# A linear-attention and two-MLP kernel: attention matmuls packed per head, decays referred to the chunk's end

**Profiler page.** The page is one execution under the profiler, slowest core; times in us unless marked ns, Lnnn a source line. Parts: engine busy times, 40 slices in busy tenths (PEclk is TensorE's granted clock), DMA queues, the critical chain, the costliest instruction groups (busy, mean ns, idle before and its releaser), DMA issues.

```text
span 1035.1 us, 16390 instructions
## 1 busy us (share of the span) xinstructions
PE 976.8 (94%) x5682; PEld 930.4 (90%) x5682; DVE 689.9 (67%) x989; ACT 443.1 (43%) x862; POOL 371.6 (36%) x317
## 2 busy tenths in 40 slices
PE   3678889999999999999999999999999999999996
PEld 2457778999989999899999999999999999999996
DVE  7869989989889889799889566333433343333332
ACT  2225545455454454454554675332323333333332
POOL 6635556666567666666656430000000000000000
PEclk9669999999999999999999999999999999999998
DMA  5234322121121321221212442010101010100000
GB/s 178 102 109 128 128 64 75 52 84 54 51 88 61 101 78 53 66 74 51 86 52 66 149 127 79 1 47 1 47 1 46 0 46 0 46 12 34 24 1 26
DMA packets 16941, 64.21 MB, mean 62 GB/s; under 512 B 2144, under 2 KB 2144, under 8 KB 16864
## 3 DMA queue, kind: packets, MB, share of 16 engines
q1 hardware_dynamic: 16864, 63.24, 18.3%
HBM read 51.44 MB, written 9.44 MB: 59 GB/s over the span
## 4 chain that ended last, share of the span: by engine, by line
PE 85%; DVE 7%; issue 4%; POOL 1%; DMA 1%; ACT 1%; DVEq 0%; SPq 0%; ACTq 0%; POOLq 0%
PE acc L897 37%; PE hid L886 36%; PE att L849 4%; PE att L865 3%; PE att L860 3%; PE att L874 2%; DVE decay L660 1%; DVE w_lo L739 1%; DVE g_lo L751 1%; PE att L830 1%; DVE act_c L784 1%; DVE decay L629 1%; DVE state L728 0%; PE att L836 0%; PE att L837 0%
## 5 line engine op out<-in xcount | busy, mean ns | idle before, releaser
L886 PE MATMUL hid<-x_hl,w_hi 128*128 128x384 f32 x1536 | 391.4, 335 | 8.1 <-DMA x_hl<-x_last 5.0
L886 PEld LDWEIGHTS hid<-x_hl,w_hi 128*128 128x128 f32 x1536 | 278.1, 188 | 9.2 <-DMA x_hl<-x_last 5.3
L897 PE MATMUL acc<-g_hi,w_hi 128*128 128x384 f32 x768 | 268.5, 350 | 8.4 <-DVE g_lo L751 5.9
L886 PE MATMUL hid<-x_hl,w_lo 128*128 128x384 f32 x768 | 257.4, 335 | 0.0
L897 PE MATMUL acc<-g_hi,w_lo 128*128 128x384 f32 x768 | 257.1, 335 | 0.0
L897 PE MATMUL acc<-g_lo,w_hi 128*128 128x384 f32 x768 | 256.9, 335 | 0.0
L788 DVE TENSOR_TENSOR act_r<-hid,act_r 128x384 f32<-128x384 f32 x128 | 71.4, 558 | 244.8 <-ACT act_r L576 244.8
L476 POOL TENSOR_TENSOR act_r<-act_r,act_c 128x384 f32<-128x384 f32 x128 | 142.1, 1110 | 151.7 <-ACT act_c L582 150.3
L576 ACT ACTIVATE act_r<-hid 128x384 f32<-128x384 f32 x128 | 63.0, 492 | 259.5 <-PE hid L886 259.5
L751 DVE TENSOR_TENSOR g_lo<-act_r,g_hi 128x384 fp32r<-128x384 f32 x256 | 164.7, 643 | 3.8 <-ACT g_hi L556 3.1
L897 PEld LDWEIGHTS acc<-g_hi,w_hi 128*128 128x128 f32 x768 | 144.2, 188 | 19.0 <-DVE g_lo L751 9.3
(11 more groups left out here) (70 smaller groups left out, 924.5 us busy)
## 6 DMA issues: line engine op xcount, KB each, us to landing
rkw<-in_rkw SPq DMA_DIRECT2D x25, 770.0 KB, 4.9
vv<-in_v SPq DMA_DIRECT2D x26, 512.0 KB, 3.6
stage<-in_weights SPq DMA_DIRECT2D x32, 384.0 KB, 3.1
x_scratch<-acc_out SPq DMA_DIRECT2D x8, 576.0 KB, 3.0
rkw<-x_scratch SPq DMA_DIRECT2D x8, 576.0 KB, 4.0
out<-acc_out SPq DMA_DIRECT2D x8, 576.0 KB, 3.1
x_hl<-x_last SPq DMA_DIRECT2D x16, 144.0 KB, 3.7
rkw<-in_rkw SPq DMA_DIRECT2D x1, 512.0 KB, 3.6
```

The costliest lines, as they stand in the source:

```text
L886: last = nc.tensor.matmul(h_ps[f % 2][:, 0:N], w, x[:, kc, part, :], start=kc == 0 and n == 0, stop=kc == KC - 1 and n == 2)
L897: last = nc.tensor.matmul(acc_ps[m][:, 0:N], w, g[:, f % WR, :], start=f == 0 and n == 0, stop=f == FS - 1 and n == 2)
```

**Timings so far.**

- median of 3 executions: 1035.61 us (1034.04 to 1036.46)
- the profiled execution: span: 1035.1 us
- PE (TensorE matmuls) busy: 976.8 us (94%), 5682 instructions
- DVE (VectorE) busy: 689.9 us (67%), 989 instructions
- ACT (ScalarE) busy: 443.1 us (43%), 862 instructions
- POOL (GpSimd) busy: 371.6 us (36%), 317 instructions
- 0 to 60 us (first tile's attention): PE busy: 42.0 us of 60
- 60 to 130 us: PE, DVE busy: 57.1, 64.6 us of 70
- 200 to 270 us: PE, DVE busy: 69.9, 62.4 us of 70
- 700 to 1035 us (second MLP): PE busy: 325.9 us of 335

**Reference program.**

```python
for t in range(S):
    kt, vt, rt, wt = (k[:, :, t], v[:, :, t], r[:, :, t], w[:, :, t])
    cur = np.einsum('bhd,bhe->bhde', u[None] * kt, vt)
    y[:, :, t] = np.einsum('bhd,bhde->bhe', rt, state + cur)
    state = wt[:, :, :, None] * state + np.einsum('bhd,bhe->bhde', kt, vt)
# x = y, heads side by side, (3072, 384)
h = x @ w_in;  g = where(h >= 1, h, where(h <= -1, 0, (h + 1)**2 / 4));  x = g @ w_out
h = x @ w_in2; g = h * sigmoid(1.702 * h);                               out = g @ w_out2
```

**Patch.** Scores: before, four matmuls of 128x128 stationary keys by 256 columns of queries spread block-diagonally (`r_bd`, copied by ScalarE); now eight matmuls, each on one head's 64 rows, by 128 columns, the two heads of a pair into two PSUM banks. The state update: before, four matmuls of 128 by 128 columns, of which the diagonal blocks were read; now eight of a 64-column stationary by 64 columns. The output: the same matmuls, but all four of the state first and then the eight of the scores. Tasks AA0 and AA1 become one AA (the mask on VectorE is still two instructions of 128x512).

Decays: before, a clamp, a forward scan, a comparison with the unclamped decays and a reciprocal of all 128x512 elements in two halves. Now a backward scan gives for each step the product of the decays behind it in the chunk (the factor of the keys), a reciprocal of 4 elements a partition seeds a forward scan (the factor of the queries), and the state is kept multiplied by the next chunk's total. The check of the decays becomes two sums of squares on ScalarE, added up on GpSimd; the check of the result becomes one addition on GpSimd instead of two operations.

```diff
-TASKS = 6
+TASKS = 5
-TK, DG, AA0, AA1, YY, UU = range(TASKS)
+TK, DG, AA, YY, UU = range(TASKS)
+BANK = {TK: 0, DG: 1, YY: 1, UU: 2}
+AA_BANKS = (2, 0)
 # GpSimd
-    check_decays(t, c)                     # good *= same            (128x512 bf16)
-    nc.gpsimd.tensor_tensor(finite, x_new, x_new, ALU.subtract)
-    nc.gpsimd.tensor_tensor(good, good, finite, ALU.add)
+    nc.gpsimd.tensor_tensor(range_sum, range_sum, range_new, ALU.add)      # 128x2
+    nc.gpsimd.tensor_tensor(x_sum, x_sum, x_new, ALU.add)                  # 128x512
 # ScalarE
-    def spread(t, c):
-        for hh in range(2):
-            nc.scalar.activation(r_bd[rows, :, hh, :], pairs(r_dec[b][rows, :]), ACT.Copy)
+    def take_range(t, c):
+        nc.scalar.activation(squares, suffix[:, 1:1 + SCAN], ACT.Square, accum_out=range_new[:, 0:1])
+        nc.scalar.activation(squares, prod, ACT.Square, accum_out=range_new[:, 1:2])
 # VectorE
-    def decays(t, c):
-        nc.vector.tensor_scalar(decay[:, :, 1:CW], part_w(b)[:, :, 1:CW], W_MIN, W_MAX, ALU.max, ALU.min)
-        nc.vector.tensor_tensor_scan(prod, decay, restart, 0.0, ALU.mult, ALU.add)
+    def suffixes(t, c):
...
+        wait(dve, state_ready, (t.chunk(c) - 1) * 2)
+        nc.vector.tensor_tensor_scan(suffix[:, 1:1 + SCAN][:, ::-1],
+                                     rkw[b][:, 2 * NT + 1:2 * NT + 1 + SCAN][:, ::-1],
+                                     restart, 0.0, ALU.mult, ALU.add)
     def queries(t, c):
-        nc.vector.tensor_copy(total[:, b, :, :], prod[:, :, C:CW])
+        nc.vector.reciprocal(seed[:, :, 0:1], after[:, :, 0:1])
+        nc.vector.tensor_tensor_scan(prod, part_w(b), seed, 0.0, ALU.mult, ALU.add)
         nc.vector.tensor_tensor(pairs(r_dec[b]), pairs(part_r(b)), prod[:, :, 0:C], ALU.mult)
-    def inverses(t, c, half):
-            nc.vector.tensor_tensor(same, part_w(b)[:, :, 1:CW], decay[:, :, 1:CW], ALU.is_equal)
-        nc.vector.reciprocal(decay[:, js, 1:CW], prod[:, js, 1:CW])
     def attend(t, c, task):
# past the first tile: TK suffixes(c+1); DG diag_y, queries(c+1); AA both masks; YY x_new, x low; UU state
# before:              DG diag_y, decays(c+1); AA0 mask, queries; AA1 mask, inverse; YY x_new, inverse, x low; UU state
                 elif task == UU:
-                    wait(dve, total_done, t.chunk(c + 1))
+                    wait(dve, suffix_done, t.chunk(c + 2))
...
                         nc.vector.tensor_tensor(state[rows, :, rows], state_sum[rows, :, :],
-                                                total[rows, b, :, :].to_broadcast([HP, NJ, HP]), ALU.mult)
+                                                after[rows, :, 0:1].to_broadcast([HP, NJ, HP]), ALU.mult)
 # TensorE
-                elif task in (AA0, AA1):
-                    for jj in range(NJ // 2):
-                        nc.tensor.matmul(bank[:, jj * 2 * C:(jj + 1) * 2 * C], k_dec[b][:, j * C:(j + 1) * C],
-                                         r_bd[:, j, :, :].rearrange("p h c -> p (h c)"), start=True, stop=True)
+                elif task == AA:
+                    wait(pe, r_dec_done, t.chunk(c + 1))
+                    wait(pe, state_ready, t.chunk(c) * 2)
+                    wait(pe, k_nat_ready, t.chunk(c + 1))
+                    for j in range(NJ):
+                        for hh, rows in enumerate(HEADS):
+                            nc.tensor.matmul(x_ps[AA_BANKS[hh]][:, cols], k_dec[b][rows, cols],
+                                             r_dec[b][rows, cols], start=True, stop=True)
                 elif task == YY:
+                    if not first:
+                        for j in range(NJ):
+                            nc.tensor.matmul(bank[:, cols], state[:, j, :], r_dec[b][:, cols], start=j == 0, ...)
                     for j in range(NJ):
-                        if not t.restarts(c):
-                            nc.tensor.matmul(bank[:, cols], state[:, j, :], r_dec[b][:, cols], start=True, ...)
                         for hh in range(2):
                             nc.tensor.matmul(bank[rows, cols], vv[b][:, NT + h * HP:NT + (h + 1) * HP], a, ...)
                 elif task == UU:
-                    wait(pe, a_ready, t.chunk(c) * 2 + 1)
+                    wait(pe, a_ready, t.chunk(c + 1) * 2)
                     for j in range(NJ):
-                        nc.tensor.matmul(bank[:, cols], k_nat[:, cols], vv[b][:, NT + j * P:NT + (j + 1) * P], ...)
+                        for hh, rows in enumerate(HEADS):
+                            nc.tensor.matmul(x_ps[BANK[UU]][rows, to], k_nat[:, h],
+                                             vv[b][:, NT + h.start:NT + h.stop], start=j == 0, ...)
```

More of the change, by code:

```diff
@@ L23 @@
 NT = NJ * C
[L24 to L25 removed]
+SCAN = NJ * CW
+RKW = 2 * NT + SCAN + 1
+TASKS = 5
 HEADS = (slice(0, HP), slice(HP, P))
[L27 removed]
+TK, DG, AA, YY, UU = range(TASKS)
 XBANKS = 3
+BANK = {TK: 0, DG: 1, YY: 1, UU: 2}
+AA_BANKS = (2, 0)
 WR = 4
 STAGES = 3
[L31 removed]
+CONSTS = 6
 EARLY = CPT
[L33 removed]
+RANGE = 1e30
 F32 = mybir.dt.float32
@@ L149, in build @@
         one_half = sb("one_half", [P, 1])
-        same = sb("same", [P, NJ, C], BF16)
-        finite = sb("finite", [P, NJ, C], BF16)
-        good = sb("good", [P, NJ, C], BF16)
+        squares = sb("squares", [P, SCAN], BF16)
+        range_new = sb("range_new", [P, 2])
+        range_sum = sb("range_sum", [P, 2])
+        fine = sb("fine", [P, 3])
+        x_sum = sb("x_sum", [P, NJ, C], BF16)
         w_bad = sb("w_bad", [P, 2])
@@ L189, in program @@
             rk_lo_done = sem("rk_lo_done")
-            r_bd_done = sem("r_bd_done")
-            done = [sem(f"task{n}_done") for n in (TK, DG, AA0, YY, UU)]
+            done = [sem(f"task{n}_done") for n in range(TASKS)]
             tk_done, dg_done, aa_done, y_done, u_done = done
@@ L437, in products_lo, with add_range @@
                                                 ).then_inc(rk_lo_done, 1)
[L439 to L445, removed]
+                    def add_range(t, c):
+                        wait(pool, range_taken, t.chunk(c + 1) * 2)
+                        pool.wait_ge(cleared, 2)
+                        wait(pool, range_added, t.chunk(c))
+                        nc.gpsimd.tensor_tensor(range_sum[:, :], range_sum[:, :], range_new[:, :], ALU.add
+                                                ).then_inc(range_added, 1)
                     def check_result(t, c):
                         wait(pool, x_new_ready, t.chunk(c + 1))
+                        pool.wait_ge(cleared, 2)
                         wait(pool, x_checked, t.chunk(c))
[L452 to L457, removed]
+                        nc.gpsimd.tensor_tensor(x_sum[:, :, :], x_sum[:, :, :], x_new[:, :, :], ALU.add
+                                                ).then_inc(x_checked, 1)
                     def attend(t, c, task):
-                        if t is not START and task == TK:
-                            check_decays(t, c)
-                        if task == (TK if t is START else AA0):
+                        if task == (TK if t is START else AA):
                             products(t, c + 1)
@@ L530, in attend @@
                             wait(act, u_done, t.chunk(c))
-                            nc.scalar.activation(k_nat[:, :], x_ps[TK % XBANKS][:, :], ACT.Copy).then_inc(k_nat_ready, 1)
-                        elif task == (DG if t is START else AA1) and not (t is START and c == CPT - 1):
+                            nc.scalar.activation(k_nat[:, :], x_ps[BANK[TK]][:, :], ACT.Copy).then_inc(k_nat_ready, 1)
+                        elif task == (DG if t is START else AA) and not (t is START and c == CPT - 1):
+                            take_range(t, c + 1)
                             products_hi(t, c + 1)
                         elif task == YY:
-                            if not (t is START and c == CPT - 1):
-                                spread(t, c + 1)
                             if c == 0:
@@ L626, in decays @@
                             wait(dve, rkw_loaded[b], (t.nth_of_parity(c) + 1) * 16)
-                        wait(dve, prod_done, t.chunk(c))
+                        wait(dve, consts, CONSTS)
                         wait(dve, k_dec_done, t.chunk(c))
[L629 to L632, removed]
@@ new lines, in queries @@
+                        nc.vector.reciprocal(seed[:, :, 0:1], after[:, :, 0:1]).then_inc(seed_done, 1)
+                        wait(dve, seed_done, t.chunk(c + 1))
+                        wait(dve, r_dec_done, t.chunk(c))
+                        nc.vector.tensor_tensor_scan(prod[:, :, :].rearrange("p j c -> p (j c)"),
+                                                     part_w(b).rearrange("p j c -> p (j c)"),
+                                                     seed[:, :, :].rearrange("p j c -> p (j c)"),
+                                                     0.0, ALU.mult, ALU.add).then_inc(prod_done, 1)
@@ L662, in attend @@
                     def attend(t, c, task):
```

(106 more changed lines are left out.)

110 lines of the change are left out of this document (52 added, 58 removed).

**Forecast.** Past 130 us TensorE was taken to bound the kernel, VectorE close behind. Matmuls 34 us, VectorE's relief up to 130 us 3, first tile 10: 47 us less, 2 back for new waits, so 990 us, range 974 to 1008.

**Effect.** Run time went up by 0.66%.

The changed kernel takes 1039.83 us (1039.03 to 1042.1, 5 executions) against 1034.04 us (1032.62 to 1036.46) of the kernel before, run beside it: a ratio of 1.0066, 95% interval 1.0047 to 1.0085. It is slower, where 990 us was forecast. The profiled executions span 1040.0 and 1035.1 us.

What follows compares the result with a forecast made beforehand.

Steps and rivals of the forecast that it cites:

- TensorE sets the end past 130 us: Whole kernel past 130 us: TensorE busy 69.9 of 70 us, so each microsecond of attention matmuls removed is one saved.
- output 3.15 to 2.0: Output matmuls of a chunk, grouped by shape: estimated at 0.5 + 1.1 + some changeover, 2.0 us for 3.15.
- scores 0.6: Score matmuls of a chunk: two halves of 0.87 us become sixteen half-height instructions, about 1.1 us if they pair, 0.6 saved.
- state update 0.1: State update matmuls of a chunk: nearly nothing gained, 0.1 us.
- 34 us in 21 chunks: All attention matmuls on TensorE: about 1.6 us saved in each of 21 chunks, 34 us together.
- VectorE loses 3.5 us a chunk: VectorE's decay work: two reciprocals, clamp, comparison and copy go, a 2053 ns scan comes, some 3.5 us a chunk less.
- the first tile's attention ends 10 us earlier: First tile, a chain without cover: about 10 us earlier, 3.5 at the first chunk, the rest from shorter scores and output.
- The 3 us that this was to bring back up to 130 us: From 60 to 130 us: lighter VectorE work returns perhaps 3 us of the 13 that TensorE idles.
- I take 2 back for new waits: Task DG: about 5.5 us of VectorE work in one step of about 4 us, so 2 us of gain lost.
- The way to the other side: Strongest case against: half-height matmuls do not pair, shape changes cost the same, DG stalls TensorE; about 1042 us, slower 0.04.
- a lump in DG: Part of the case against: VectorE's work gathered in task DG stalls TensorE 2 us a chunk.
- the sum: Whole kernel: the forecast gains added up to 47 us less, before 2 us were taken back.

**Why the prediction was wrong.**

The prediction was 990 us, faster; measured were 1039.83 us, slower than before by 0.66% (interval 0.47 to 0.85%).

The main cause: the x of the next tile came late. A tile can start only when a small transfer, issued behind the last chunk's output on ScalarE and VectorE, has brought the last piece of its x. The change moved two pieces of work that nobody counts as critical, and the issue of that transfer went from 2.4 to 6.7 us behind the output's matmuls. The two are ScalarE's rk_hi, which held up x_new by 2.2 us, and GpSimd's k_dec and rk_lo (the next chunk's keys), beside which VectorE's low parts of x took 2.0 us longer. TensorE paused 1.9 us at the tile's end shown, and the granted clock read 0.77 in the 5 us with the pause and 0.88 in the next 5. Against the kernel before, the six tile ends between the first and the last store cost 29 us, more than the 24 us won everywhere else. With either piece of work moved back the pause at that tile's end shrank to 0.2 to 0.4 us, and the kernel took 1008.33 us (GpSimd's keys held until VectorE's low parts are done) or 999.65 us (ScalarE's rk_hi one task later). With both, it took 1001.32 us. At the odd tiles' ends each delay alone nearly fits into the slack of some 1.75 us, and only together do they break it. Two of the even tiles' ends, where the loop jumps, keep a pause of 2.2 to 3.0 us in all three (3.8 in the changed kernel). The same two pieces also made TensorE wait inside the tiles: of the 34 us that moving rk_hi took off between the first and the last store, some 23 come from the tile ends and some 11 from inside.

Point by point:

- TensorE sets the end past 130 us, so what its matmuls lose is saved if VectorE keeps up. The condition was too narrow. VectorE did keep up (50.9 of 70 us busy, 62.4 before), but TensorE was no longer full (66.6 of 70 us): the chain over ScalarE, GpSimd and VectorE had become the limit at the tile's end, and in part in the DG and YY steps too (4.2 and up to 5.81 us, for 3.59 and 5.26 with rk_hi moved).
- The matmuls would be 1.6 us a chunk shorter (output 3.15 to 2.0, scores 0.6, state update 0.1), 34 us in 21 chunks. Right in kind, and near in size for a chunk, though the three terms add up to 1.85. Where no engine waits, a chunk's steps went from 22.34 to 20.78 us: 1.56 us. The output step gained 1.03, the scores 0.44 (the sixteen half-height instructions take 1.16 us), the state update 0.10. But three of the 21 chunks begin a batch and have no state matmuls to group: their output step is 4.36 us before and after, and only 0.54 us is gained. That makes 30 us in all, not 34. The Trainium skill, TensorEngine Tiling (Array Packing), section Key Properties, says that tiles of the array work independently and that changing the tiling mode drains it. The trace agrees that the tiles run side by side, with sixteen half-width instructions in 1.09 us where eight of full width take 1.05, and that a change costs time: the MLP matmuls take 0.1 us more on each side of such a group (1.66 for 1.56 us).
- VectorE loses 3.5 us a chunk, and the first tile's attention ends 10 us earlier. Right: VectorE's busy time fell by 104 us, 4.2 us for each of the 25 times that a chunk's decays are taken, and the first MLP matmul stood 10.0 us earlier (57.4 for 67.3 us). The 3 us that this was to bring back up to 130 us did not show in the changed kernel: from the first MLP matmul to the first store it gained 1.5 us, matmuls included; with rk_hi moved it gained 9.2.
- "I take 2 back for new waits, since task DG now holds about 5.5 us of VectorE work." This step failed, in size and in place. VectorE's work in DG was not the trouble: with rk_hi moved, and that work as it was, the step is 3.59 us, of which 3.12 are MLP. The waits that moving rk_hi took away had cost 42 us of profiled span (1040.0 against 998.1 us). They arose because the merged task AA put ScalarE's rk_hi into the same step as the GpSimd products that it needs, and because without the long reciprocals nothing held GpSimd's k_dec back from running beside VectorE's low parts.
- The way to the other side was matmuls that do not pair, changes of shape as dear as before and a lump in DG, 1042 us. The time was near by chance: the half-height matmuls did pair (1.16 us for 1.74 us of work before), there were fewer changes, and the wait stood elsewhere.

Without those waits most of the sum stands: with rk_hi moved the kernel is 36 us below the 1035.58 of the kernel before beside it, for 45 forecast. Of the 9 that are missing, 4 are the matmuls' smaller gain (30 us for 34), and about 5 lie at two ends of even tiles, where the pause at the loop's jump was 1.74 and 1.30 us in the kernel before and is 2.44 and 2.23 us with rk_hi moved. At the first of these the transfer does not seem to be what TensorE waits for: it was issued at 259.50 us and, if it took 4.7 to 5.1 us as at the odd ends, landed by 264.6, an estimate, while the first matmul stood at 266.77. What holds it was not tested.

**What to carry to other kernels.**

When work is taken off a full engine, look for the hand-over that has the least slack (here an estimated 1.75 us between the landing and the need, once a tile) and follow every engine's order up to it, not just the busy times. An in-order engine that waits for a partner in the same step holds up all that stands behind it, so put a consumer one task behind its producer. A slow operation can be a useful brake: ask what will start earlier when it is gone, and beside whom.

**What the runs showed of the hardware.**

- VectorE and GpSimd stood in each other's way almost completely, not by shares: in the changed kernel VectorE's x_hl subtraction began at 349.45 and ended at 350.90, 0.42 us after GpSimd's k_dec had ended (350.48), and x_last ended at 352.21, 0.16 us after rk_lo (352.05). Alone they take 0.56 and 0.28 us. With rk_hi moved, x_hl began later beside k_dec (326.55) and again ended 0.41 us after it (327.62 and 327.21). The Trainium skill, SBUF — State Buffer, section Summary: rules for kernel authors, says that a VectorE operation with two SBUF inputs and a GpSimd one that reads SBUF block each other wholly, the later until the first is done; the trace agrees.
- A pause of TensorE did not always lower the clock. After 1.89 us of idling in the changed kernel, 1.96 us with the output's matmuls grouped in the kernel before, and 2.23 us with rk_hi moved, the matmuls of the new tile's first step ran at the lower of the clock's two levels (two of 384 columns in 0.84 for 0.51 us). After 1.74 us in the kernel before and 2.27 us with both pieces of work moved back they kept 0.51 us, and the clock read 1.00. Here the length of the pause alone did not decide it. With rk_hi moved the first step of such a tile, at the lower level, took 5.26 us; with both moved, at the full one, 3.68.
- Grouping matmuls by shape was worth 1.05 us a chunk for six changes of shape fewer (with nothing else changed, the output's step went from 6.29 to 5.24 us), two thirds of all that the matmuls gained.
